# Seven half-size products in place of eight for the first matrix product of the last stage

### Which function is being tuned?

```python
def _moe2_ref(x, w_in, w_out, g_ln):
    h = x @ w_in
    h_max = np.max(h, axis=-1, keepdims=True)
    e = np.exp(h - h_max)
    sm = e / (np.sum(e, axis=-1, keepdims=True) + 1e-09)
    solu = h * sm
    mu = np.mean(solu, axis=-1, keepdims=True)
    var = np.mean((solu - mu) ** 2, axis=-1, keepdims=True)
    ln = (solu - mu) / np.sqrt(var + 1e-06) * g_ln
    return ln @ w_out
```

### What was edited?

Tiles 2 to 11 are taken in pairs, q = 1 to 5. A pair's 256 tokens and the 512 values of x are each halved, as are the 1024 columns, and the first product is made of seven products of halves (six matmuls of 512 columns each), where four blocks of two such products stood before: 42 matmuls for a pair in place of 48. Tiles 0 and 1 stay as they were. Four sums of blocks of `w_in` are made by GpSimd at the beginning of expert 0, stored to DRAM, and loaded into parts of `x_all` that are free late in expert 3. Seven blocks of x2 (three of them plain, four sums) are made and split by GpSimd for each pair; ScalarE no longer rounds x2. ScalarE copies four partial results of a pair from PSUM into z, VectorE adds three others to them, and the softmax then reads z in SBUF and not PSUM.

```diff
+            def x2_first(q):
...
+                x2_split_block(q, 0, a11, base + 1)
+                x2_split_block(q, 1, a12, base + 3)
+                gp.tensor_tensor(a, a21, a22, ALU.add).then_inc(x2_step, 1)
+                gp.wait_ge(x2_step, base + 5)
+                gp.tensor_tensor(b, a, a11, ALU.subtract).then_inc(x2_step, 1)
+                gp.wait_ge(x2_step, base + 6)
+                x2_split_block(q, 4, b, base + 7)
+                x2_split_block(q, 3, a, base + 9)
+
+            def x2_second(q):
...
+                gp.tensor_tensor(a, a12, b, ALU.subtract).then_inc(x2_step, 1)
+                gp.tensor_tensor(d, a11, a21, ALU.subtract).then_inc(x2_step, 1)
+                gp.wait_ge(x2_step, base + 11)
+                x2_split_block(q, 6, a, base + 13)
+                gp.wait_ge(x2_step, base + 12)
+                x2_split_block(q, 5, d, base + 15)
+                x2_split_block(q, 2, a22, base + 17)
...
                     if scaled and p == FB // 2 - 1:
                         add_y(e, 1)
+                        x2_first(1)
+                        power(0)
+                        x2_second(1)
+                        power(1)
                     for f in (2 * p, 2 * p + 1):
                         down_piece(e, f, scaled)
...
+            for j in range(FB // 2):
+                t_forms(j)
             for e in range(E_N - 1):
...
-            split_x2(2, 0)
-            power(0)
-            split_x2(3, 1)
-            power(1)
-            add_y(E_N - 1, NC - 1)
...
+            x2_first(2)
+            power(2)
+            x2_second(2)
+            power(3)
+            for q in range(2, TT // 2):
+                if q + 1 < TT // 2:
+                    x2_first(q + 1)
+                    x2_second(q + 1)
+                power(2 * q)
+                if q == 2:
+                    add_y(E_N - 1, NC - 1)
+                power(2 * q + 1)
...
+            def part_copy(q, part):
+
+                t, half, product = ((2 * q, 0, 1), (2 * q, 1, 3), (2 * q + 1, 1, 4), (2 * q + 1, 0, 7))[part]
+                act.wait_ge(last_full, LAST * (q - 1) + product)
...
+                act.activation(z_of(t, t % 2)[:, half * TC:(half + 1) * TC], bank[:, b, :], ACT.Copy).then_inc(last_copied, 1)
...
+            def part_sum(q, part):
...
+                dve.tensor_tensor(z, bank[:, b, :], z, ALU.add).then_inc(last_summed, 1)
...
+            def seventh(q, b, k, moving, start):
+
+                pe.wait_ge(x2_step, X2_STEP * (q - 1) + (4, 4, 18, 10, 8, 16, 14)[k])
+                for dd in range(2):
+                    hi, lo = (x2_block(q, k, part)[:, dd, :] for part in range(2))
+                    mh, ml = (moving(part, dd) for part in range(2))
+                    pe.matmul(bank[:, b, :], hi, mh, start=(start and dd == 0), stop=False, skip_group_check=True)
+                    pe.matmul(bank[:, b, :], hi, ml, start=False, stop=False, skip_group_check=True)
+                    mm = pe.matmul(bank[:, b, :], lo, mh, start=False, stop=(dd == 1), skip_group_check=True)
+                mm.then_inc(last_full, 1)
...
-            def step(t, r):
-                turn_rows(t, r)
-                hidden(t + 3, 1 - r)
-                project(t, r)
...
+            first_products(1)
+            turn_rows(0, 0)
+            next_products(1)
+            turn_rows(1, 1)
+            project(0, 0)
+            last_product(1)
+            project(1, 1)
+            for q in range(2, TT // 2):
+                t = 2 * q - 2
+                turn_rows(t, 0)
+                first_products(q)
+                turn_rows(t + 1, 1)
+                next_products(q)
+                project(t, 0)
+                last_product(q)
+                if q + 1 < TT // 2:
+                    project(t + 1, 1)
```

More of the change, by code:

```diff
@@ L64 @@
 FORMS = 7
+T_FORM = 2 * 2 * DM
+T_EARLY = 5 * TC * 2
+BLOCK = 2 * HC
 XC = 2 * DB * TC
@@ L89, in build @@
         x_rows = nc.dram_tensor("x_rows", [NC, P, FORMS * FORM], F32).ap()
+        t_rows = nc.dram_tensor("t_rows", [P, 4 * T_FORM], F32).ap()
         x_all = sb("x_all", [P, NC * XC], F32R)
@@ L166, in build @@
             form_tail = sb("form_tail", [P, 2 * FORM], F32R, moe)
[L167 removed]
+            x2_spare = sb("x2_spare", [P, BLOCK], F32R, moe)
+            x2_hi, x2_lo = ([form_tail[:, (2 * part + r) * DM:(2 * part + r + 1) * DM].rearrange("p (d t) -> p d t", d=DB)
                              for r in range(2)] for part in range(2))
@@ L174, in build @@
             o_buf = [sb(f"o_buf{r}", [P, DM], F32, last) for r in range(2)]
+            x2_last = sb("x2_last", [P, BLOCK], F32R, last)
         bank = ctx.enter_context(nc.psum_tensor("bank", [P, 8, 512], F32))
@@ L190, in z_of, with last_bank, t_form, x2_block @@
         def z_of(t, r):
-            return z_buf[2 if isinstance(t, int) and t == TT - 1 else r]
+            return z_buf[t % 3]
+        def last_bank(q, which):
+            return 7 if which == 2 and q == 1 else which
+        def t_form(form, part, dd):
+            first = (2 * form + part) * 2 * DM + dd * DM
+            first += XSPLIT if first < T_EARLY else -T_EARLY
+            return x_all[:, first:first + DM]
+        def x2_block(q, k, part):
+            if q % 2 == 1:
+                first = 4 * T_FORM - T_EARLY + k * BLOCK
+                tile = x_all
+            else:
+                tile, first = (form_tail, k * BLOCK) if k < 4 else ((x_all, XSPLIT - BLOCK), (x2_spare, 0), (x2_last, 0))[k - 4]
+            return tile[:, first + part * HC:first + (part + 1) * HC].rearrange("p (d t) -> p d t", d=2)
+        X2_STEP = 18
+        LAST = 7
         def w_block(w, f, k):
@@ L338, in build @@
         o_stored = [sem(f"o_stored{r}") for r in range(2)]
+        t_raw_in = [sem(f"t_raw_in{r}") for r in range(2)]
+        t_step = sem("t_step")
+        t_out = sem("t_out")
+        t_in = sem("t_in")
+        x2_step = sem("x2_step")
+        last_full = sem("last_full")
+        last_copied = sem("last_copied")
+        last_summed = sem("last_summed")
         form_full = sem("form_full")
@@ L508, in load_downs, with load_t_raw, store_t @@
                     load_half(piece + r, 1, down_in)
+            def load_t_raw(j):
+                for k in range(2):
+                    sp.dma_start(w_raw[j % 2][:, k * DM:(k + 1) * DM],
+                                 weights_in[E_N * FB + FB // 2 * k + j, :, 0:DM]).then_inc(t_raw_in[j % 2], 16)
+            def store_t(j):
+                sp.wait_ge(t_step, 12 * (j + 1))
+                source = form_tail[:].rearrange("p (a t) -> p a t", t=P)
+                target = t_rows[:].rearrange("p (a t) -> p a t", t=DM)[:, :, j * P:(j + 1) * P]
+                sp.dma_start(target, f32(source)).then_inc(t_out, 16)
             sp.dma_start(p_now[:], p_row(0)).then_inc(p_loaded, 16)
-            load_ups(FB)
-            load_downs(FB)
+            for j in range(2):
+                sp.wait_ge(down_split, FB - 1 + j)
+                load_t_raw(j)
             for c in range(NC):
@@ L526, in _ @@
                 sp.dma_start(target, f32(source)).then_inc(stage_out[batch % 2], 16)
+                if batch < 4:
+                    store_t(batch)
+                    if batch < 2:
+                        load_t_raw(batch + 2)
+                if batch == 3:
+                    load_ups(FB)
+                    load_downs(FB)
             for piece in range(FB + 2, (E_N + 1) * FB, 2):
@@ L533, in _ @@
                 load_downs(piece)
+            sp.wait_ge(form_full, EVENTS * (FB // 2) * (E_N - 1) * NC)
+            sp.dma_start(f32(x_all[:, 0:4 * T_FORM - T_EARLY]), t_rows[:, T_EARLY:]).then_inc(t_in, 16)
             with sp.Fori(0, TT // 2) as j:
@@ L731, in w_forms, with x2_split_block, x2_sources @@
                 split(s4, a, 10)
+            def x2_split_block(q, k, sums, step):
+                hi, lo = (x2_block(q, k, part) for part in range(2))
+                gp.tensor_scalar(hi, sums, 1.0, 1.0, ALU.mult, ALU.mult).then_inc(x2_step, 1)
+                gp.wait_ge(x2_step, step)
+                gp.tensor_tensor(lo, sums, f32(hi), ALU.subtract).then_inc(x2_step, 1)
+            def x2_sources(q):
+                blocks = [y_tiles[:, 2 * k:2 * k + 2, (2 * q + m) * P:(2 * q + m + 1) * P] for m in range(2) for k in range(2)]
+                sums = [w_raw[0][:, 0:HC], w_raw[0][:, HC:TC], w_raw[1][:, 0:HC]]
+                return blocks, [s.rearrange("p (d t) -> p d t", d=2) for s in sums]
@@ new lines, in x2_first @@
+            def x2_first(q):
+                (a11, a12, a21, a22), (a, b, d) = x2_sources(q)
+                base = X2_STEP * (q - 1)
+                if q == 1:
+                    gp.wait_ge(form_full, EVENTS * (FB // 2) * (E_N - 1) * NC)
+                    gp.wait_ge(up_split, (E_N + 1) * FB)
+                else:
+                    gp.wait_ge(x2_step, base)
+                    gp.wait_ge(u_full, 2)
+                    if q >= 3:
```

(184 more changed lines are left out.)

5 lines of the change are left out of this document (removed).

### What did one profiled run look like?

How to read it: one execution, slowest core, us unless ns; L and a number is a source line. 1 busy time by engine, 2 the same in 40 slices (tenths; PEclk the granted TensorE clock), 3 DMA queues, 4 the chain that set the end, 5 groups by cost and what they waited for, 6 DMA issues and landing times.

```text
span 886.9 us, 14335 instructions
## 1 busy us (share of the span) xinstructions
PE 878.1 (99%) x5088; PEld 786.2 (89%) x5088; DVE 471.1 (53%) x975; ACT 321.6 (36%) x734; POOL 451.9 (51%) x525
## 2 busy tenths in 40 slices
PE   8999999999999999999999999999999999999998
PEld 7999999999888888899999999999999998888886
DVE  7888898889556641223233323244332424755563
ACT  6888888888411111122222111112212111322222
POOL 7377664662461049952059962089950489411110
PEclk9999999999999999999999999999999999999999
DMA  6776678753447353154042263231560031000001
GB/s 203 174 215 182 163 184 210 199 129 90 94 155 244 120 215 106 49 226 167 13 183 91 82 237 134 88 139 48 202 237 13 13 110 34 13 24 24 12 25 48
DMA packets 45114, 108.55 MB, mean 122 GB/s; under 512 B 6800, under 2 KB 19728, under 8 KB 42744
## 3 DMA queue, kind: packets, MB, share of 16 engines
q1 hardware_dynamic: 38808, 66.66, 25.9%
q10 hardware_dynamic: 6240, 41.03, 12.8%
HBM read 69.83 MB, written 14.32 MB: 95 GB/s over the span
## 4 chain that ended last, share of the span: by engine, by line
PE 95%; POOL 2%; DVE 1%; issue 1%; DMA 0%; ACT 0%; SPq 0%; POOLq 0%; DVEq 0%
PE bank L1396 10%; PE bank L1397 10%; PE bank L1398 10%; PE bank L1336 8%; PE bank L1313 7%; PE bank L1324 7%; PE bank L1417 7%; PE bank L1415 7%; PE bank L1416 7%; PE bank L1509 2%; PE bank L1384 2%; PE bank L1385 2%; PE bank L1507 2%; PE bank L1508 2%; PE bank L1383 2%; PE bank L1475 2%
## 5 line engine op out<-in xcount | busy, mean ns | idle before, releaser
L923 ACT ACTIVATE g_hi<-c_even 128x512 fp32r<-128x512 f32 x36 | 22.8, 634 | 240.5 <-DVE c_even L1170 240.5
L1038 DVE TENSOR_SCALAR_CACHE_REDUCE masked<-bank 128x768 f32<-128x768 f32 x96 | 91.7, 957 | 14.2 <-PE bank L1313 7.5
L1045 DVE TENSOR_TENSOR pt_lo<-bank,pt_hi 128x384 fp32r<-128x384 f32 x192 | 97.4, 549 | 2.3 <-ACT pt_hi L814 2.3
L814 ACT ACTIVATE pt_hi<-bank 128x384 fp32r<-128x384 f32 x192 | 84.1, 491 | 26.8 <-PE bank L1324 26.8
L805 ACT ACTIVATE prob<-masked,row_min 128x768 f32<-128x768 f32 x96 | 90.2, 939 | 8.9 <-issue 5.2
L679 POOL TENSOR_SCALAR wa_hi<-w_raw 128x512 fp32r<-128x512 f32 (+1 forms) x32 | 19.9, 623 | 126.4 <-PE bank L1417 80.5
L1164 DVE TENSOR_TENSOR c_odd<-bank,c_odd 128x256 f32<-128x256 f32 x36 | 15.3, 425 | 127.8 <-PE bank L1417 127.8
L1324 PE MATMUL bank<-ident,prob 128*128 128x128 f32 x576 | 79.0, 272 | 0.4 <-DVE pt_lo L1045 0.2
L1396 PE MATMUL bank<-g_hi,wa_hi 128*128 128x512 f32 x192 | 75.2, 391 | 0.0
L1396 PE MATMUL bank<-g_hi,wb_hi 128*128 128x512 f32 x192 | 75.2, 391 | 0.0
L1397 PE MATMUL bank<-g_lo,wb_hi 128*128 128x512 f32 x192 | 75.1, 391 | 0.0
(11 more groups left out here) (234 smaller groups left out, 2478.2 us busy)
## 6 DMA issues: line engine op xcount, KB each, us to landing
x_all<-x_rows ACTq DMA_DIRECT2D x9, 2560.0 KB, 8.5
w_raw<-weights_in SPq DMA_DIRECT2D x64, 256.0 KB, 2.9
q_hihi<-q_hi SPq DMA_DIRECT2D x30, 192.0 KB, 4.0
x_all<-x_rows ACTq DMA_DIRECT2D x5, 1024.0 KB, 10.6
x_rows<-x_all SPq DMA_DIRECT2D x18, 256.0 KB, 3.4
w_raw<-weights_in SPq DMA_DIRECT2D x8, 512.0 KB, 7.2
form_tail<-x_rows ACTq DMA_DIRECT2D x4, 1024.0 KB, 11.3
k_raw<-k_t SPq DMA_DIRECT2D x8, 384.0 KB, 4.7
```

The costliest lines, as they stand in the source:

```text
L814: act.activation(pt_hi[:, m % PT, :], turned(m), ACT.Copy).then_inc(pt_hi_done, 1)
L1038: dve.tensor_scalar(halves(masked[k % 3][:]), slot(r), CLAMP, None, ALU.min, ALU.min, accum_out=row_min[:, k % 3:k % 3 + 1]).then_inc(slot ...
L1045: dve.tensor_tensor(pt_lo[:, m % PT, :], turned(m), f32(pt_hi[:, m % PT, :]), ALU.subtract).then_inc(pt_lo_done, 1)
```

### What were the times without the change?

| what | value |
|---|---|
| median of three runs | 889.62 us (889.1 to 890.02) |
| the profiled execution | 888.7 us, span 886.9 us |
| PE busy | 878.1 us (99%) |
| DVE busy | 471.1 us (53%) |
| ACT busy | 321.6 us (36%) |
| POOL busy | 451.9 us (51%) |
| granted clock of TensorE | 1.00 |

### Did it help?

Run time went up by 0.76%.

The changed kernel takes 895.95 us (895.64 to 896.25, four runs) against 889.36 us (888.97 to 890.02) for the kernel before on the same chip: ratio 1.0076, 95% interval 1.0065 to 1.0088. It is 6.6 us slower, where 884.6 us was forecast. Its profiled execution has a span of 894.1 us against 886.9.

The account below looks back on a forecast made before the run. The prediction took TensorE (PE) to bound the last stage: 889.6 us, less 6.8 for 30 matmuls fewer, plus 1.8 at the edges, gives 884.6 us, range 882.7 to 888.0.

Parts of the forecast that it names:

- The sums of weights cost nothing, as GpSimd is nearly idle there: Expert 0: the sums of weights fall on a GpSimd that the page shows nearly idle (slices 13 and 14), costing nothing.
- TensorE bounds the last stage, and 30 matmuls fewer at 0.227 us give 6.8 us: Last stage, five tile pairs: TensorE is busy throughout 800 to 820 us, so 30 matmuls fewer save 6.8 us.
- The edges cost 1.8 us: Start and end of the last stage: about 0.8 us waiting for a copy and about 1 us at the last tile.
- The copy behind the second exponential: Start of the last stage, around 755.8 us: the third product waits about 0.8 us for this copy.
- the last tile's wait: End of the last stage: turning the last tile waits about 1 us for its statistics, one product less hiding them.
- Behind the first pair TensorE waited for no copy of ScalarE: Middle pairs of the last stage: copies and sums between products hide behind one product (1.4 us) or a set of transposes.
- The strongest way to a slower kernel: Last stage: half-size GpSimd operations cost as much as full ones, 23 us a pair, kernel about 897 us; slower: 0.09.
- the 0.65 estimated: Last stage, GpSimd: 18 half-size operations per pair at most 0.65 us each, 11.7 us of a pair's 21 to 23.

### Why was the prediction wrong?

**The main cause of the 6.6 us is a chain through one staging buffer in expert 0, which the prediction did not look at.** The sums of `w_in` are made there in four sets. GpSimd writes each to the same buffer, from which it is stored, and the next set waits for that store, 28.2 us in all. So the sets end at 322.5 us. The stores of the sums of x, in order behind theirs on SyncE, come up to 13 us later than in the kernel before; VectorE waits 3.5 and 4.0 us for its staging buffers, its next `g_lo` is late, and TensorE idles for 5.2 us and then does a dozen matmuls at 0.43 us in place of 0.227, 2.5 us more. Hole and slow matmuls make 7.7 us, against which the last stage gains 2.7. With the second and fourth set in another buffer, and all work and all bytes moved kept, the kernel took 887.14 us in place of 895.95 (the kernel before took 888.85 and 889.36 us on the same chips). With the sums made but not stored it took 887.31 us, and without the sums 887.13 us.

**"The sums of weights cost nothing, as GpSimd is nearly idle there": wrong, and this step turned a gain into a loss.** The sums alone, added to the old kernel, cost 7.7 us (896.71 us against 889.0). The idle share was read rightly: in the kernel before, GpSimd waited 61 us in two stretches there, room enough for their 35 us. What was left out is what each set waits for, and who waits on the same in-order queues. The kernel's code has both: each set waits for the store of the one before, and these stores stand between those of the sums of x. A sum of busy time can't show that.

**How firmly it is tied to the queues.** With the stores moved behind later stage stores the kernel took 892.83 us: the first hole went, and another came because the addition of y stood behind the last set on GpSimd. With that addition moved too it took 895.81 us: expert 0 was free of holes, and the late weights of expert 1 cost as much. So the order decided where the lateness of the chain came out. Of the kernels that make and store the sums, only the one with two buffers lost it.

**"TensorE bounds the last stage, and 30 matmuls fewer at 0.227 us give 6.8 us": the mechanism was right.** The last stage with its seven products, without the sums, made the kernel 1.9 us faster (887.13 against 889.0), and in that trace it was 2.8 us shorter on TensorE, from its first matmul to its last. Where no wait fell, a pair took 22.3 us in place of 23.6, which is the six matmuls saved but for 0.1 us.

**"The edges cost 1.8 us": mis-sized, and in part in the wrong places.** In the changed kernel 6.8 us of matmuls fewer left a stage only 2.7 us shorter, so 4.1 us went, not 1.8. The waits of TensorE in that stage are 3.7 us, against 0.6 before. The copy behind the second exponential cost 0.8 us, as forecast. A second wait of 0.75 us for a copy of ScalarE, 1.6 us before the transposes of tile 3 and 0.35 us before those of tile 5 were not forecast; the last tile's wait was 0.2 us, not 1. As the trace reads, the one before tile 3 comes from the late start of the sums of x2 for the second pair, which begin only at 774.8 behind the last weights: the power of tile 2 waits 2.1 us in GpSimd's order, VectorE falls behind, and the turned rows of tile 2 are read late. With two powers moved forward that hole closed and the one before tile 5 opened wider; the time fell by 0.55 us, which is within the spread of the runs. What makes the wait before tile 5 is not shown. Behind the first pair TensorE waited for no copy of ScalarE, as forecast. Had only these edges been wrong, the kernel would have taken about 887.1 us, inside the range of 882.7 to 888.0.

**The strongest way to a slower kernel was named wrongly.** It was half-size operations on GpSimd as dear as full ones. Subtractions and additions took mostly 0.74 us, against 1.29 for a full one and the 0.65 estimated (single ones beside VectorE up to 1.72), and from 780 to 860 us GpSimd waited for nothing but statistics.

**"GpSimd's work slows VectorE" was the rival that the trace suggested, and it is not the cause.** VectorE's sums went from 0.42 to as much as 0.96 us, and in the kernel with two buffers they still did, which showed no hole. In the changed kernel it adds to the delay once there is one: the sums that lead up to the late `g_lo` ran from 316.65 to 321.84, 5.2 us, where the kernel before needed 2.75. So up to 2.4 us of the hole are an estimate for this slowing; no run separates it.

**Open.** The sums alone (+7.7 us) and the last stage alone (-1.9) give 5.8 of the 6.6 us. In the profiled execution of the change the first expert already began 1.7 us late, after attention, whose code is the same. In the other kernels' traces it began 0.35 to 1.4 us late. No run isolates that. In the kernel before with the sums alone, the slow matmuls were fewer (seven intervals): its hole and these cost 6.1 us, and a start 1.0 us late makes up part of the rest.

### What carries over to other kernels?

Before work is put into an engine's idle time, write down what each piece of it waits for and what will stand behind it on every in-order queue, the one that issues its transfers included; busy shares say nothing of either. A loop that makes, stores and makes again through one buffer waits for each store, so try a second buffer before its place is tuned. When moving a queue entry only moves a hole, the lateness lies further up the chain.

### What did the runs show of the hardware?

VectorE and GpSimd slowed each other. A VectorE operation with two inputs in SBUF, 128x256, took 0.42 us alone and up to 0.96 us while GpSimd made its sums. In the trace after, the same operations took 0.41 to 0.42 us from 309.2 to 312.0, when GpSimd stood waiting. Casts with one input went from 0.29 to as much as 0.83 us. GpSimd's own sums of that size took 0.74 us, and 0.92 or so when VectorE was at work; one took 1.72 us in the last stage, beside a multiplication of 128x1024 on VectorE of 1.74 us. The Trainium skill has a rule for this in "SBUF — State Buffer", section "SBUF: two separate sides": GpSimd and a VectorE operation with two inputs in SBUF take a shared port pair as an exclusive lock, for a whole instruction. By that rule, the trace agrees: 0.96 us is more than the 0.42 by less than one GpSimd instruction of 0.74.

A hole of TensorE cost more than it lasted. After 5.0 us of idling the matmuls started 0.43 us apart for another 5 us, at granted clocks of 0.64 and 0.68 by 5 us windows (levels of 1.2 and 2.4 GHz), 2.5 us more in the change. In the kernel with the reordered stores, 3.6 us of idling was followed by 14 such intervals, 2.9 us more; in the old kernel with the sums added, 4.5 us was followed by only seven, 1.5 us more. So the extra cost did not grow with the length of the hole. The hole of 1.6 us before tile 3 had no slow matmuls behind it that the starts show.
